# Splitting a folded weight in eight pieces over eight expert items, and starting the second MLP inside the expert loop

**Profile.** The page is one execution under the profiler, slowest core; times in us unless marked ns, Lnnn a source line. Parts: engine busy times, 40 slices in busy tenths (PEclk is TensorE's granted clock), DMA queues, the critical chain, the costliest instruction groups (busy, mean ns, idle before and its releaser), DMA issues.

```text
span 974.8 us, 17947 instructions
## 1 busy us (share of the span) xinstructions
PE 916.3 (94%) x6799; PEld 812.9 (83%) x6799; DVE 433.2 (44%) x705; ACT 409.5 (42%) x618; POOL 389.8 (40%) x230
## 2 busy tenths in 40 slices
PE   2889999989998999899999999989999999999996
PEld 2579988888887769799899999988888889898986
DVE  4978999999875412522222222222313130313130
ACT  5888988788572422322223222231313131313121
POOL 7648565765744346916527736600010101010101
PEclk9989999999999999999999999999999999999998
DMA  9615552552391376235244436101100101000000
GB/s 238 139 28 104 98 107 59 134 111 59 96 317 52 126 252 221 96 108 171 81 132 159 121 107 241 42 30 37 42 25 18 48 1 66 0 33 1 33 1 33
DMA packets 160151, 91.81 MB, mean 94 GB/s; under 512 B 128576, under 2 KB 152896, under 8 KB 160064
## 3 DMA queue, kind: packets, MB, share of 16 engines
q1 hardware_dynamic: 146912, 67.21, 25.8%
q10 hardware_dynamic: 10080, 13.89, 4.4%
q0 software_dynamic: 3072, 9.49, 2.5%
HBM read 71.77 MB, written 18.81 MB: 93 GB/s over the span
## 4 chain that ended last, share of the span: by engine, by line
PE 79%; DVE 9%; ACT 4%; issue 3%; POOL 3%; ACTq 0%; DVEq 0%; POOLq 0%
PE psum L1961 20%; PE psum L1898 13%; PE psum L1920 13%; PE psum L1973 10%; PE psum L427 8%; PE psum L1734 3%; PE psum L1801 3%; PE psum L1760 3%; PE psum L1752 1%; PE psum L1718 1%; PE psum L1771 1%; DVE arena L1268 1%; PE psum L1668 1%; DVE wfold_half L1607 1%; PE psum L1670 1%
## 5 line engine op out<-in xcount | busy, mean ns | idle before, releaser
L1961 PE MATMUL psum<-x2t,ring 128*128 128x512 f32 x864 | 197.1, 389 | 0.0
L1961 PEld LDWEIGHTS psum<-x2t,ring 128*128 128x128 f32 x864 | 162.1, 188 | 33.4
L427 PE MATMUL psum<-arena 128*128 128x128 f32 x925 | 128.0, 280 | 31.7 <-DVE arena L1191 19.1
L825 POOL DMA_INDIRECT out_dram<-arena x24 | 23.1, 962 | 319.4 <-ACT arena L1169 319.4
L427 PEld LDWEIGHTS psum<-arena 128*128 128x128 f32 x925 | 107.9, 144 | 45.7 <-POOL arena L654 19.0
L1898 PE MATMUL psum<-ring,f_xt 128*128 x558 | 137.3, 400 | 4.5 <-DVE f_xt L1581 4.5
L1920 PE MATMUL psum<-ring,f_ht 128*128 x744 | 137.1, 339 | 2.0 <-DVE f_ht L1587 2.0
L1920 PEld LDWEIGHTS psum<-ring,f_ht 128*128 128x128 f32 x744 | 128.1, 188 | 2.3 <-issue 2.3
L1898 PEld LDWEIGHTS psum<-ring,f_xt 128*128 128x128 f32 x558 | 103.7, 190 | 26.1 <-issue 4.9
L1622 DVE TENSOR_TENSOR ab_f<-psum,a_sb 128x512 f32<-128x512 f32 x48 | 33.2, 692 | 204.6 <-ACT a_sb L1159 204.6
L1973 PE MATMUL psum<-wfold_half,ab 128*128 128x384 f32 x576 | 102.8, 336 | 0.0
(11 more groups left out here) (178 smaller groups left out, 1349.7 us busy)
## 6 DMA issues: line engine op xcount, KB each, us to landing
stage<-in_moe_w_dram SPq DMA_DIRECT2D x16, 1536.0 KB, 7.2
y_dense<-arena ACTq DMA_DIRECT2D x31, 194.0 KB, 2.9
arena<-x_by_expert ACTq DMA_DIRECT2D x28, 194.0 KB, 2.5
arena<-y_dense SPq DMA_DIRECT2D x24, 194.0 KB, 3.7
arena<-in_a_re_dram SPq DMA_DIRECT2D x24, 192.0 KB, 3.8
arena<-in_a_im_dram SPq DMA_DIRECT2D x24, 192.0 KB, 3.9
arena<-in_q_dram SPq DMA_DIRECT2D x24, 192.0 KB, 2.7
arena<-in_k_dram SPq DMA_DIRECT2D x24, 192.0 KB, 3.6
```

What stands on the lines that cost most here:

```text
L427: return nc.tensor.transpose(psum[:, bank, c0:c0 + P], src, ident)
L1961: last = mm(psum[:, bank + j % 2, :], m_half[m][x][:, kc, j * P:(j + 1) * P], x2t[y][:, kc, :], start=(kc == 0 and x + y == 0), stop=(kc = ...
```

**Old kernel.**

| | us |
|---|---|
| median of three executions | 978.86 |
| the profiled execution's own time | 976.55 |
| its span, first to last instruction | 974.8 |
| PE busy | 916.3 (94%) |
| PE weight loads busy | 812.9 (83%) |
| DVE, ACT, POOL busy | 433.2, 409.5, 389.8 |
| mean granted TensorE clock | 0.988 |

**Computes.**

```
for t in range(768):                       # per batch and head, a 48 x 48 complex state
    S = a_n[t] * S + k[t] v[t]^T           # a_n: a scaled to magnitude <= 0.999
    y[t] = q[t] @ real(S)
x = rows of y                              # 3072 x 384
e = argmax(x @ w_gate); g = softmax(x @ w_gate)[e]
x = g * (relu(x @ w1[e]) @ w2[e])          # one expert per row
out = (((x @ m1) * (x @ m2)) @ m3) @ m_out # second MLP
```

**Change tried.** The cast and the subtraction of `wfold` become eight of 128 x 384 each. ACT casts piece `i - 3` behind `copy_ht(i)` for items 3 to 10 (`upper_wfold`), DVE subtracts piece `i - 4` behind `lower_ht(i)` for items 4 to 11 (`lower_wfold`).

The four loads of the rows of group 0 go from SP to ACT, one behind `copy_ht` of each of the items 14 to 17 (`load_first_x2`).

The transposes of group 0 go from the seam into the loop: two blocks behind `transpose_h(28)`, the third behind `transpose_h(29)`. Their casts go behind `copy_ht(28)` and `copy_ht(29)`, their subtractions behind `lower_ht(28)` and `lower_ht(29)`.

`both(0)` is cut in two. Its column block `j` = 0 is computed between `transpose_h(30)` and `down(30)`, with banks 0 and 1 in place of 4 and 2 (`second_bank`, `first_bank`). Blocks 1 to 7 follow `down(30)`. Block 1 writes bank 5 first, which `down(30)` has written too, and waits for `fy_copied` of item 30, as it did before; it now stands directly behind `down(30)`.

```diff
--- before.py
+++ after.py
@@ -428,10 +428,20 @@
 
         NB = NT // 4
         WFOLD_ITEM = 3
+        X2_ITEM = 14
+        assert ready_item(0) < X2_ITEM and WFOLD_ITEM + NJ < X2_ITEM and X2_ITEM + 4 < NS - 3
 
         def x2_bank(n, kc):
 
             return kc % 2 if n else 6 + kc % 2
+
+        def first_bank(n, j):
+
+            return 1 if (n, j) == (0, 0) else 2 + j % 2
+
+        def second_bank(n, j):
+
+            return 0 if (n, j) == (0, 0) else 4 + j % 2
 
         def m3_buf(i):
 
@@ -598,8 +608,7 @@
                 sp.dma_start(m_raw[i].rearrange("p (k j) -> p k j", k=KC), src.rearrange("(k p) j -> p k j", p=P)
                              ).then_inc(m_loaded, 16)
 
-            sp.wait_ge(wfold_lo, 1)
-            for n in range(NB):
+            for n in range(1, NB):
                 sp.wait_ge(y_stored, 16 * ready_item(n))
                 if n >= 2:
                     sp.wait_ge(tx2_done, (n - 1) * KC)
@@ -1125,6 +1134,15 @@
                         act.wait_ge(a_done, n * NJ)
                     nc.scalar.copy(x2t[0][:, kc], psum[:, x2_bank(n, kc), :]).then_inc(x2_hi, 1)
 
+            def upper_wfold(j):
+                act.wait_ge(wfold_loaded, 16)
+                nc.scalar.copy(wfold_half[0][:, j], wfold_sb[:, j]).then_inc(wfold_hi, 1)
+
+            def load_first_x2(t):
+                act.wait_ge(wfold_lo, NJ)
+                act.wait_ge(y_stored, 16 * ready_item(0))
+                act.dma_start(x2[:, 0, t], ys_d[t * P:(t + 1) * P, :]).then_inc(x2_loaded[0], 16)
+
             act.wait_ge(table_ready, 1)
             copy_xt(0)
             fold_rows(NJ - 1, fold_out_late)
@@ -1138,12 +1156,16 @@
                     load_rows(i + 2)
                 store_rows(i - 1)
                 copy_ht(i)
-                if i == WFOLD_ITEM:
-                    act.wait_ge(wfold_loaded, 16)
-                    nc.scalar.copy(wfold_half[0], wfold_sb).then_inc(wfold_hi, 1)
+                if WFOLD_ITEM <= i < WFOLD_ITEM + NJ:
+                    upper_wfold(i - WFOLD_ITEM)
+                if X2_ITEM <= i < X2_ITEM + 4:
+                    load_first_x2(i - X2_ITEM)
+                if i == NS - 3:
+                    copy_x2(0, 0, 2)
+                if i == NS - 2:
+                    copy_x2(0, 2, KC)
             relu_h(NS - 1)
             store_rows(NS - 2)
-            copy_x2(0, 0, KC)
             copy_ht(NS - 1)
             store_rows(NS - 1)
 
@@ -1156,7 +1178,7 @@
                     act.wait_ge(a_done, n * NJ + j + 1)
                     if n or j >= 2:
                         act.wait_ge(ab_ready, n * NJ + j - 1)
-                    nc.scalar.copy(a_sb[:, j % 2], psum[:, 2 + j % 2, :]).then_inc(a_copied, 1)
+                    nc.scalar.copy(a_sb[:, j % 2], psum[:, first_bank(n, j), :]).then_inc(a_copied, 1)
                     if j:
                         upper_ab(n, j - 1)
                 upper_ab(n, NJ - 1)
@@ -1586,8 +1608,13 @@
                     hi, lo = [t[:, 4 * half:4 * half + 4, :].rearrange("p j t -> p (j t)") for t in f_ht]
                     V.tensor_tensor(lo, psum[:, 3 + half, :], hi.bitcast(fp32), ALU.subtract).then_inc(ht_lo, 1)
 
-            def lower_x2(n):
-                for kc in range(KC):
+            def lower_wfold(j):
+                dve.wait_ge(wfold_hi, j + 1)
+                V.tensor_tensor(wfold_half[1][:, j], wfold_sb[:, j], wfold_half[0][:, j].bitcast(fp32), ALU.subtract
+                                ).then_inc(wfold_lo, 1)
+
+            def lower_x2(n, k0, k1):
+                for kc in range(k0, k1):
                     dve.wait_ge(x2_hi, n * KC + kc + 1)
                     V.tensor_tensor(x2t[1][:, kc], psum[:, x2_bank(n, kc), :], x2t[0][:, kc].bitcast(fp32), ALU.subtract
                                     ).then_inc(x2_lo, 1)
@@ -1602,11 +1629,13 @@
                 lower_xt(i + 1)
                 copy_y(i - 1)
                 lower_ht(i)
-                if i == WFOLD_ITEM:
-                    dve.wait_ge(wfold_hi, 1)
-                    V.tensor_tensor(wfold_half[1], wfold_sb, wfold_half[0].bitcast(fp32), ALU.subtract).then_inc(wfold_lo, 1)
+                if WFOLD_ITEM < i <= WFOLD_ITEM + NJ:
+                    lower_wfold(i - WFOLD_ITEM - 1)
+                if i == NS - 3:
+                    lower_x2(0, 0, 2)
+                if i == NS - 2:
+                    lower_x2(0, 2, KC)
             copy_y(NS - 2)
-            lower_x2(0)
             lower_ht(NS - 1)
             copy_y(NS - 1)
 
@@ -1619,7 +1648,7 @@
                     dve.wait_ge(a_copied, n * NJ + j + 1)
                     if j >= 2 or later(n):
                         dve.wait_ge(ab_lo, n * NJ + j - 1)
-                    V.tensor_tensor(ab_f[:, j % 2], psum[:, 4 + j % 2, :], a_sb[:, j % 2], ALU.mult).then_inc(ab_ready, 1)
+                    V.tensor_tensor(ab_f[:, j % 2], psum[:, second_bank(n, j), :], a_sb[:, j % 2], ALU.mult).then_inc(ab_ready, 1)
                     if j:
                         lower_ab(n, j - 1)
                 lower_ab(n, NJ - 1)
@@ -1627,7 +1656,7 @@
             for n in range(NB):
                 mul_ab(n)
                 if n < NB - 1:
-                    lower_x2(n + 1)
+                    lower_x2(n + 1, 0, KC)
 
 
         @block.tensor
@@ -1941,24 +1970,29 @@
                 transpose_x(i + 1)
                 down(i - 1)
                 transpose_h(i)
+                if i == NS - 3:
+                    transpose_x2(0, 0, 2)
+                if i == NS - 2:
+                    transpose_x2(0, 2, KC)
             up(NS - 1)
             down(NS - 2)
-            transpose_x2(0, 0, KC)
             transpose_h(NS - 1)
-            down(NS - 1)
-
-
-            def both(n):
-                pe.wait_ge(x2_lo, KC * (n + 1))
-                for j in range(NJ):
+
+            def both(n, j0, j1):
+                if j0 == 0:
+                    pe.wait_ge(x2_lo, KC * (n + 1))
+                for j in range(j0, j1):
                     if n or j >= 2:
                         pe.wait_ge(ab_ready, n * NJ + j - 1)
-                    elif j == 1:
+                    elif j == 0:
+                        pe.wait_ge(relu_done, 2 * NS)
+                        pe.wait_ge(xt_lo, NS)
+                    else:
                         pe.wait_ge(fy_copied, NS)
-                    for m, bank in ((1, 4), (0, 2)):
+                    for m, bank in ((1, second_bank(n, j)), (0, first_bank(n, j))):
                         for kc in range(KC):
                             for x, y in TERMS:
-                                last = mm(psum[:, bank + j % 2, :], m_half[m][x][:, kc, j * P:(j + 1) * P], x2t[y][:, kc, :],
+                                last = mm(psum[:, bank, :], m_half[m][x][:, kc, j * P:(j + 1) * P], x2t[y][:, kc, :],
                                           start=(kc == 0 and x + y == 0), stop=(kc == KC - 1 and x == 1))
                     last.then_inc(a_done, 1)
 
@@ -1977,12 +2011,14 @@
                         transpose_x2(n + 1, KC - 1, KC)
 
             pe.wait_ge(m_split, 4)
+            both(0, 0, 1)
+            down(NS - 1)
             for n in range(NB):
-                both(n)
+                both(n, 0 if n else 1, NJ)
                 if n < NB - 1:
                     transpose_x2(n + 1, 0, KC - 1)
                 if n == 0:
-                    pe.wait_ge(wfold_lo, 1)
+                    pe.wait_ge(wfold_lo, NJ)
                 project(n)
```

**Effect.** Faster: a run takes 0.57% less time than it did.

Six executions of the changed kernel took 971.58 to 975.27 us, median 972.83; six of the kernel before 976.23 to 980.54, median 978.98. The ratio is 0.9943, with a 95% interval of 0.9924 to 0.9963: 0.57% or some 5.6 us faster (the two medians lie 6.1 us apart).

What follows compares the result with a forecast made beforehand. PE bounds 79% of the span, so only its idle places pay: split 5.37 - 3.6 = 1.8 us plus seam 3.4 us, together 5.2 us, giving 972.5 us from 977.7; range 967.5 to 976.8, the forecast's own 970 to 975.5.

Steps and rivals of the forecast that it cites:

- The wait of the pieces: DVE's `wfold` pieces of items 4, 7, 8, 11 wait out POOL's subtraction, costing 3.6 of the split's 5.37 us.
- the signs: Expected in the trace: four pieces of 6 to 7 us, PE idle 0.5 to 1.1 us before the next `up`.
- The seam: Between the expert items and second MLP: 3.74 us of PE idle removed, 0.9 added, gain 3.4 us.
- new wait: At the seam, block 1 of `both(0)` waits for DVE's `copy_y(30)`: PE stands 0.9 us.
- moved transposes: The twelve transposes of `x2`, moved into items 28 and 29, cost about 1.2 us wherever they stand.
- The loads from ACT: Four DMA issues on ACT in items 14 to 17: taken at nothing, at most 0.5 us each, 2 us in all.
- the two bounds: An ACT piece of the `wfold` cast costs between 0.35 and 0.60 us.
- The pieces slip through: Rival at the split: DVE asks before POOL, all 5.37 us come back, 8.8 us gained, 968.9 us; chance 0.18.
- All eight are caught: Rival: every piece meets POOL's work, 8 us lost against 8.8, 977 us; chance 0.10 together with gain eaten otherwise.
- Short stalls drop the clock: Rival: each of four stalls brings 1.6 us of slow matmuls, 6.4 us more, 978.9 us; chance 0.06.
- The change doesn't do what it says at the seam: Rival: `down(30)` or its copy comes 2 us later, half the 3.4 lost, 974.2 us; inside the range, no separate chance.
- The level of the median: Baseline for the forecast: mean 977.7 us of four executions in two pairs, giving 972.5; 973.7 from the median of 978.86.

Runs made afterwards that it cites:

- Split alone: Only the eight `wfold` pieces, in the change's items, added to the kernel before, seam as before: 976.26 us, ratio 0.9980.
- the seam alone: The change with `wfold` split whole behind item 3 as before, keeping only the seam's edits: 974.97 us, ratio 0.9956 to the kernel before.
- quiet items and other banks: The change with DVE's pieces in items 5, 6, 9, 10 and block 1 on banks 4 and 3: 970.12 us, ratio 0.9885 to the kernel before.
- the change again: The unaltered change measured once more against the kernel before, on another chip: 973.80 us, ratio 0.9935.
- the run with the pieces ahead: The change with each DVE piece ahead of `lower_ht(i)` instead of behind it, same items: 970.42 us, ratio 0.9902 to the kernel before.

**Why the prediction was right.**

*The wait of the pieces* was right in kind, place and size: items 4, 7, 8 and 11, and no others. I had four stalls at 1.1, 1.0, 0.5 and 1.0, together 3.6 us. Against 9.50 the items took 10.47, 10.39, 9.95 and 10.39, so 1.0, 0.9, 0.45 and 0.9, together 3.2 us. The term is 0.4 us too large. Of that some 0.1 per stall is my end of `lower_xt` and PE's answer, each a few hundredths late (in item 7's clock 10.10 and 10.48, measured 10.04 and 10.39). Split alone: 1.8 forecast, 2.1 measured. Of the signs, PE was to idle 0.5 to 1.1 us before the next `up`; it idles 0.69, 0.66, 0.21 and 0.66, so that of item 8 is below the range.

*The seam* was forecast at 3.4 and brought 3.2. Its new wait was put at 0.9; 0.71 stand in the trace, and 0.9 came back when the wait was taken away. From the start of `down(30)` to block 1 it is 5.06 us (5.16 forecast), against 4.19 without the wait. Block 0 took 4.22 us for the 4.1. The moved transposes were put at 1.2 us; items 28 and 29 are 10.39 and 9.97 long against 9.51 and 9.55, 1.3 us more. The errors of the two halves, +0.3 and -0.2, nearly cancel; that the sum is off by only 0.1 us is luck.

*The loads from ACT* cost nothing. One issue, the two casts of `copy_ht` beside it and the activation behind it, ACT:

```profile
502.60 0.59 ACT L1127 CAST f_ht<-psum 128x512 fp32r<-128x512 f32 x1 [4.77 <-PE psum L427]
502.70 0.34 ACTq L1144 DMA_DIRECT2D arena<-y_dense  x1
503.08 0.59 ACT L1127 CAST f_ht<-psum 128x512 fp32r<-128x512 f32 x1
504.33 0.60 ACT L1119 ACTIVATE arena<-psum 128x512 f32<-128x512 f32 x1 [0.65 <-PE psum L1927]
```

The issue takes 0.34 us, and ACT still idles 0.65 in front of the activation, as in rows 5. One thing I had not seen: the issue is written behind `copy_ht` and starts beside the first of its two casts. The casts on ACT cost 0.53 us each, between the two bounds:

```profile
L1139 ACT CAST wfold_half<-wfold x8: 522/526/528, 395.8 to 464.6; 128x384 fp32r<-128x384 f32 x8
```

*The rivals.* "The pieces slip through" rested on margins of 0.06 and 0.15 us. In every profile with full pieces in these items POOL was first, by 0.05 to 0.06 us in item 4 and by 0.12 to 0.14 in item 7. "All eight are caught" is out by the 0.55 us of the others. "Short stalls drop the clock" is out: the `up` behind each stall took 4.35 to 4.39 us, and the clock was 1.00 in those stretches. Only the idle time of 3.45 us, in the seam alone, was again followed by an `up` of 5.99 us. So the 1.6 us of slow clock that the change removed stood behind one long stall, and none stands behind four short ones. "The change doesn't do what it says at the seam" is out by the 5.06 us.

*The level of the median.* I took the mean of two pairs of executions, 977.7 less 5.2. The 972.83 fit within 0.3 us, and that is luck, since the reason doesn't hold: later executions of the kernel before, on other chips, fill the gap between the pairs (977.33, 977.67, 978.14) and go up to 983.78, so there are no two levels. The scatter is that of the stage in front of `up(0)`: the two profiled executions of the change differ by 1.5 us in the span, by 1.44 in the start of `up(0)`.

What moves that start? Up to 267 us the two kernels are level: the same DVE instruction starts at 266.56 us before and at 266.86 after. This is so although the clock of the first 60 us was lower before (0.94 against 0.97), and that from 60 to 90 us too (0.94 against 1.00). Of the 2.16 us by which `up(0)` is later after the change, the other 1.9 arise behind that point. Stretches from 267 us on, the kernel before, the change, and quiet items and other banks:

```profile
267.00:356.00 89.00, 85.40 (x857) 67.28 (x856) 44.71 (x108) 39.61 (x60) 38.38 (x30) 1.00 0.53 180
```

```profile
267.00:356.00 89.00, 85.95 (x850) 69.25 (x851) 44.93 (x109) 39.82 (x60) 38.68 (x31) 0.96 0.52 171
```

```profile
267.00:356.00 89.00, 84.54 (x843) 67.97 (x843) 44.43 (x108) 39.40 (x59) 38.69 (x31) 0.96 0.48 162
```

From that instruction to `up(0)` it takes 90.1 us in the first, 91.9 in the second and 94.3 in the third. Over all eleven profiles it takes 90.1 to 91.1 us in the six with a clock of 1.00 in this stretch, and 91.8 to 94.3 us in the five with 0.94 to 0.98. So the later starts go with a lower granted clock there; what lowers it, in unedited code, was not tried.

**What to carry to other kernels.**

Splitting a long VectorE instruction shortens its own work and not its wait. If it reads two operands in SBUF beside GpSimd's work, find where GpSimd's long instructions start and put the pieces in front of these (here beside a short cast) or into a gap: here that was worth 3.1 and 3.2 us more with the same work. Where a kernel is moved across a wait, ask what the engine meets directly behind the moved work: here a PSUM bank, and naming another gave 0.9 us back. And compare the stretch behind the first edited instruction, not the span, when an unedited stage scatters by more than the change is worth.

**What was not expected of the hardware.**

An engine that waits goes ahead of the other's next instruction even where that is ready at once; the prediction counted with it from rows 3, and it held for a short piece too: the cast behind the caught piece took 3.08 us for 2.75, and the cast behind the whole subtraction 5.90. It had left open whether a few hundredths decide: a piece that starts 0.05 us behind POOL's subtraction waits for the whole of it (the change again). What it did not expect is how little longer POOL's records are: behind and beside a piece of 0.55 us POOL's cast is 0.33 us longer and its subtraction 0.2 (in the run with the pieces ahead), where 0.5 was expected of both. Why they are not longer by the whole piece is open.
